# Chunked linear attention: triangular inverses by groups of four chunks, and two heads per product where masked scores meet v

## The edit

Sets have sizes 2, 2, 4, 4, 4, 4, 2, 2 chunks instead of twelve sets of 2. A set of 4 chunks has 128 systems, one on each partition: the elimination runs in place in t_pair over all rows (m = s rows instead of (s+1)//2), t_half is its scratch for products, and the store of the inverse is one DMA of whole partitions. Sets of 2 are computed as before. The scratch has two buffers of full size.

In the products scores x v and inverse x sum, one matmul takes two heads: the weights are 32 x 64 (64 x 32 for the inverse) and the moving side has 80 columns. x therefore lies in both banks of p0, the even head's rows beside the odd one's, and only the blocks of a head with itself are copied out: two copies on ScalarE for batch half 0, two on VectorE for batch half 1, into an x_sb whose other blocks stay zero. As x now uses the bank in which r is transposed, the wait for r_out goes ahead of the first product, and the transposes of r move ahead of the score products of the step. The rings a_t and n_t lose one buffer each.

```diff
-    RE, RA, RN, RK, RR, RV = 12, 11, 10, 12, 2, 2
+    RE, RA, RN, RK, RR, RV = 12, 10, 9, 12, 2, 2
-        SETS = NU // 2
+        SPLIT, WHOLE = 2, 4
+        SIZE = [SPLIT, SPLIT] + [WHOLE] * ((NC - 8) // WHOLE) + [SPLIT, SPLIT]
+        SETS = len(SIZE)
+        FIRST = [sum(SIZE[:g]) for g in range(SETS + 1)]
+        LOAD_AT = [max(FIRST[g + 1], FIRST[g - 2] + LAG - 1 if g >= 2 else 0) for g in range(SETS)]
+        def own(x, t, h2):
+            rows = slice(t * HP + h2 * C, t * HP + (h2 + 1) * C)
+            return x[rows].rearrange("p b (n x) d -> p b n x d", x=2)[:, :, :, h2]
...
@@ sync, the store of a set's inverse
+                    if SIZE[g] == WHOLE:
+                        sp.dma_start(in_scratch(t_pairs, g), t_pair[:, g % 2]).then_inc(t_out, 16)
...
@@ gpsimd
                 for s in range(1, C - 1):
-                    n, m = C - 1 - s, (s + 1) // 2
-                    p_v = prod[:, 0:m * n].rearrange("p (j t) -> p j t", t=n)
-                    pool.wait_ge(elim, done)
+                    n, m = C - 1 - s, (s + 1) // 2 if split else s
+                    p_v = part[:, 0:m * n].rearrange("p (j t) -> p j t", t=n)
+                    if done:
+                        pool.wait_ge(elim, done)
...
@@ scalar
-                    act.activation(x_sb[:].rearrange("p n d -> p (n d)"), p0[:, 0, 0:8 * D], ACT.Copy).then_inc(x_out, 1)
+                    for h2 in range(2):
+                        act.activation(own(x_sb[:], 0, h2), own(x_psum, 0, h2), ACT.Copy).then_inc(x_out, 1)
...
@@ vector
+                if c is not None:
+                    dve.wait_ge(x_full, c + 1)
+                    for h2 in range(2):
+                        dve.tensor_copy(own(x_sb[:], 1, h2), own(x_psum, 1, h2)).then_inc(x_moved, 1)
...
@@ tensor
+                    pe.wait_ge(r_out, 2 * min(max(s - R_LAG, 0), NU))
                     pe.wait_ge(v_in[c % RV], 64 * (c // RV + 1))
                     pe.wait_ge(n_done, 2 * units_of(c)[1] + 2)
-                    for h in range(H):
-                        uh = units_of(c)[h // 4]
+                    for n in range(PAIRS):
+                        uh, at = units_of(c)[n // 2], 2 * par + n % 2
                         for be, bi in SIDES:
-                            quad = slice((2 * be + bi) * C, (2 * be + bi + 1) * C)
                             rows = slice(be * HP, be * HP + C)
-                            pe.matmul(p0[quad, 0, h * D:(h + 1) * D], n_t[rows, uh % RN, par * 4 + h % 4, bi, :], vp[rows, c % RV, bi, h, 0:D],
-                                      start=h == 0, stop=False, skip_group_check=True)
+                            pe.matmul(p0[bi * HP:(bi + 1) * HP, be, n * 2 * D:(n + 1) * 2 * D],
+                                      n_t[rows, uh % RN, bi, at].rearrange("p x t -> p (x t)"), vp[rows, c % RV, bi, 2 * n:2 * n + 2, 0:D],
+                                      start=n == 0, stop=False, skip_group_check=True)
...
-                    pe.wait_ge(x_out, c + 1)
-                    pe.wait_ge(r_out, 2 * min(max(s - R_LAG, 0), NU))
+                    pe.wait_ge(x_out, 2 * c + 2)
+                    pe.wait_ge(x_moved, 2 * c + 2)
                     pe.wait_ge(t_in, T_IN[set_of(units_of(c)[0])[0] + 1])
-                    for h in range(H):
-                        g, at = set_of(units_of(c)[h // 4])
+                    for n in range(PAIRS):
                         for be, bi in SIDES:
-                            quad = slice((2 * be + bi) * C, (2 * be + bi + 1) * C)
-                            rows = slice(be * HP + C, be * HP + 2 * C)
-                            last = pe.matmul(p0[rows, bi, h * D:(h + 1) * D], t_sb[quad, g % 2, at, par, h % 4, :], x_sb[quad, h, :],
-                                             start=True, stop=True)
+                            rows = slice(bi * HP, (bi + 1) * HP)
+                            last = pe.matmul(p0[be * HP + C:be * HP + 2 * C, bi, n * 2 * D:(n + 1) * 2 * D],
+                                             t_sb[rows, c // 2 % 4, n // 2, be, par, n % 2, :], x_sb[rows, be, 2 * n:2 * n + 2, :], start=True, stop=True)
...
+                ur = unit(s - R_LAG)
+                if ur is not None:
+                    pe.wait_ge(r_in, 32 * (ur + 1))
+                    if u is not None:
+                        pe.wait_ge(a_scaled, u + 1)
+                    if c is not None:
+                        pe.wait_ge(z_added, c + 1)
+                    elif ur:
+                        pe.wait_ge(r_out, 2 * ur)
+                    transposes(p0[:, 1], [raw_r[:, 2 * h:2 * h + 2].rearrange("p x d -> p (x d)") for h in range(4)]).then_inc(r_full, 1)
                 if u is not None:
...
-                ur = unit(s - R_LAG)
...
-                    transposes(p0[:, 1], [raw_r[:, 2 * h:2 * h + 2].rearrange("p x d -> p (x d)") for h in range(4)]).then_inc(r_full, 1)
```

More of the change, by code:

```diff
@@ L42, in attention_memory @@
         t.a_t = sb("a_t", [P, RA, 4, 2, 2, C])
+        t.prod = sb("prod", [P, C * C // 8])
+        t.x_sb = sb("x_sb", [P, 2, H, D])
         t.kb_n = sb("kb_n", [P, RK, 2, 4, 2, D])
-        t.n_t = sb("n_t", [P, RN, 8, 2, C])
+        t.n_t = sb("n_t", [P, RN, 2, 4, 2, C])
         t.r_t = sb("r_t", [P, RR, 2, 4, 2, 2, 2, C])
-        t.t_sb = sb("t_sb", [P, 2, 2, 2, 4, C])
+        t.t_sb = sb("t_sb", [P, 4, 2, 2, 2, 2, C])
         t.t_half = sb("t_half", [P, 2, C // 2, C])
         t.vp = sb("vp", [P, RV, 2, H, HP])
-        t.x_sb = sb("x_sb", [P, H, D])
         t.z = sb("z", [P, 2, H, HP])
@@ L54, in attention_memory @@
         t.y_t = sb("y_t", [P, H, 2, 2 * C])
-        t.mask = sb("mask", [P, C])
-        t.e_inv = sb("e_inv", [P, 16])
         t.e_end = sb("e_end", [P, RE, 16])
-        t.ident = sb("ident", [P, P])
+        t.ident = on_stage(4 * RAW + 16 * C, [[1, P]])
+        t.mask = on_stage(4 * RAW + 16 * C + P, [[1, C]])
+        t.e_inv = on_stage(4 * RAW + 16 * C + P + C, [[1, 16]])
     return t
@@ L205, in attention_part, with counts @@
         y_out = sem("y_out")
-        SETS = NU // 2
[L207 to L213, removed]
+        SPLIT, WHOLE = 2, 4
+        SIZE = [SPLIT, SPLIT] + [WHOLE] * ((NC - 8) // WHOLE) + [SPLIT, SPLIT]
+        SETS = len(SIZE)
+        FIRST = [sum(SIZE[:g]) for g in range(SETS + 1)]
+        assert FIRST[SETS] == NC
+        def counts(split, whole):
+            return [sum(split if n == SPLIT else whole for n in SIZE[:g]) for g in range(SETS + 1)]
+        ELIM = counts(2 * (C - 2) + 4, 2 * (C - 2) + 1)
+        T_OUT = counts(32, 16)
+        M_IN = counts(32, 16)
+        T_IN = counts(64, 64)
+        m_more = nc.dram_tensor("m_more", tuple(m_dram.shape), F32, kind="Internal").ap()
+        t_more = nc.dram_tensor("t_more", tuple(t_dram.shape), F32, kind="Internal").ap()
+        m_pairs = [x.rearrange("n c s t -> (n c) s t") for x in (m_dram, m_more)]
+        t_pairs = [x.rearrange("n c s t -> (n c) s t") for x in (t_dram, t_more)]
         x_t = bass.AP(x_dram.tensor, x_dram.offset, ap=[[S * H * D, B], [S, H * D], [1, S]])
@@ L228, in set_of @@
         def set_of(u):
-            return u // 2, u % 2
-        def first_chunk(g):
-            return 2 * g
+            g = max(g for g in range(SETS) if FIRST[g] <= u)
+            return g, u - FIRST[g]
         def in_scratch(scratch, g):
-            return scratch[g % 2 * HP:g % 2 * HP + HP]
+            return scratch[g % 2][0:32 * SIZE[g]]
+        LOAD_AT = [max(FIRST[g + 1], FIRST[g - 2] + LAG - 1 if g >= 2 else 0) for g in range(SETS)]
         def last_use(u):
@@ L259, in attention_part @@
         SIDES = [(be, bi) for be in range(2) for bi in range(2)]
+        PAIRS = H // 2
+        x_psum = p0[:, :, 0:H * D].rearrange("p b (h d) -> p b h d", d=D)
+        def own(x, t, h2):
+            rows = slice(t * HP + h2 * C, t * HP + (h2 + 1) * C)
+            return x[rows].rearrange("p b (n x) d -> p b n x d", x=2)[:, :, :, h2]
         def load_half(eng, src, n, half, s):
@@ L326, in load_set @@
             def load_set(g):
-                sp.wait_ge(m_out, 64 * (g + 1))
+                sp.wait_ge(m_out, 64 * FIRST[g + 1])
+                if SIZE[g] == WHOLE:
+                    sp.dma_start(t_pair[:, g % 2], in_scratch(m_pairs, g)).then_inc(m_in, 16)
+                    return
                 for half in range(2):
@@ L337, in _ @@
                         sp.wait_ge(m_in, M_IN[g - 1])
[L338 to L341, removed]
+                    for be, bi in SIDES:
+                        n0 = bi * 16 * SIZE[g] + (2 * at + be) * 8
+                        sp.dma_start(in_scratch(m_pairs, g)[n0:n0 + 8].rearrange("n s t -> s n t"),
+                                     n_t[be * HP + C:be * HP + 2 * C, u % RN, bi].rearrange("p j x t -> p (j x) t")).then_inc(m_out, 16)
                     pair = u // 2 + 2
@@ L348, in _ @@
                         next_a(pair)
-                    if at == 1 and g < 2:
+                    if s == LOAD_AT[g]:
                         load_set(g)
```

(46 more changed lines are left out.)

9 lines of the change are left out of this document (1 added, 8 removed).

## What the kernel has to compute

```python
B, H, S, D = r.shape            # 4, 8, 768, 40
state = np.zeros((B, H, D, D), dtype=np.float32)
for t in range(S):
    y[:, :, t] = np.einsum('bhd,bhde->bhe', rt, state)
    Sa = np.einsum('bhde,bhe->bhd', state, at)
    state_decay = state * wt[:, :, None, :] - np.einsum('bhd,bhe->bhde', Sa, bt)
    state = state_decay + np.einsum('bhd,bhe->bhde', vt, kt)
x = attn_out.transpose(0, 2, 1, 3).reshape(B, S, H * D)
return _moe2_ref(x=_moe_ref(x=x, **moe), **moe2)
```

## Baseline

| what | us |
|---|---|
| timed runs, median of 3 | 857.72 (856.74 to 860.2) |
| span of the profiled execution | 854.3 |
| TensorE matmuls busy | 778.7 |
| VectorE busy | 509.4 |
| ScalarE busy | 387.6 |
| GpSimd busy | 363.5 |
| GpSimd, the elimination's multiplies and adds (360 of each) | 140.2 and 143.2 |
| elimination, start of the first and of the last multiply | 37.1 and 397.3 |
| matmuls with t_sb (one chunk's inverse times x), start of first and last | 74.6 and 422.4 |

### Profiler output for the unedited kernel

The page is one execution under the profiler, slowest core; times in us unless marked ns, Lnnn a source line. Parts: engine busy times, 40 slices in busy tenths (PEclk is TensorE's granted clock), DMA queues, the critical chain, the costliest instruction groups (busy, mean ns, idle before and its releaser), DMA issues.

```text
span 854.3 us, 30420 instructions
## 1 busy us (share of the span) xinstructions
PE 778.7 (91%) x13477; PEld 721.5 (84%) x13477; DVE 509.4 (60%) x754; ACT 387.6 (45%) x521; POOL 363.5 (43%) x815
## 2 busy tenths in 40 slices
PE   4869888888999997788799999999999999999998
PEld 4767777777888886777688999999999999999998
DVE  5987567556657653323258469633796247853485
ACT  2223433433344434343356267721777118661285
POOL 5288888888888888885002100112002120030200
PEclk9899999999999997889999999999999999999999
DMA  8999789587596644643251010100101001110001
GB/s 112 154 140 145 113 115 132 107 115 121 107 122 111 134 96 94 169 74 68 72 166 34 1 38 19 47 1 1 38 19 47 1 1 38 30 36 1 1 0 47
DMA packets 255326, 61.23 MB, mean 72 GB/s; under 512 B 245568, under 2 KB 250588, under 8 KB 255196
## 3 DMA queue, kind: packets, MB, share of 16 engines
q1 hardware_dynamic: 183548, 46.83, 29.4%
q10 hardware_dynamic: 71648, 12.46, 10.4%
HBM read 45.10 MB, written 14.16 MB: 69 GB/s over the span
## 4 chain that ended last, share of the span: by engine, by line
PE 80%; issue 6%; SPq 4%; DVE 3%; ACT 3%; DMA 2%; ACTq 1%; DVEq 0%
PE p L1069 42%; PE p L710 15%; PE p L872 4%; PE p L809 4%; PE p L819 3%; PE p L1161 3%; PE p L838 2%; SPq L288 2%; PE p L732 2%; PE p L776 2%; PE p L857 2%; PE p L796 1%; DMA stage<-in_w_dram 1%; ACT s_sb L491 1%; SPq L265 1%
## 5 line engine op out<-in xcount | busy, mean ns | idle before, releaser
L458 POOL TENSOR_TENSOR t_half<-t_half,prod 128x30 f32<-128x30 f32 (+4 forms) x360 | 143.2, 398 | 28.2
L455 POOL TENSOR_TENSOR prod<-t_half,t_pair 128x30 f32<-128x30 f32 (+4 forms) x360 | 140.2, 389 | 28.2
L1384 POOL TENSOR_TENSOR big<-stage,big 128x1024 fp32r<-128x1024 f32 x12 | 28.8, 2400 | 236.8 <-DVE stage L1324 236.8
L1069 PE MATMUL p<-xs,w 128*128 128x384 f32 x560 | 110.1, 335 | 0.0
L1069 PE MATMUL p<-wsg_hi,big 128*128 128x384 f32 x384 | 98.6, 335 | 1.9 <-ACT stage L1223 1.5
L1069 PEld LDWEIGHTS p<-xs,w 128*128 128x128 f32 x560 | 98.5, 188 | 0.3
L1069 PE MATMUL p<-wo,big 128*128 128x320 f32 x576 | 87.3, 309 | 0.0
L1069 PEld LDWEIGHTS p<-wo,big 128*128 128x128 f32 x576 | 85.3, 188 | 1.2 <-issue 1.2
L1069 PEld LDWEIGHTS p<-wsg_hi,big 128*128 128x128 f32 x384 | 69.5, 188 | 2.8 <-ACT stage L1223 2.2
L1394 POOL TENSOR_TENSOR tmp<-xs 128x768 f32<-128x768 f32 x8 | 14.6, 1850 | 118.0 <-DVE big L1288 118.0
L627 DVE TENSOR_TENSOR ar_sb<-p,mask 128x512 f32<-128x512 f32 x24 | 16.6, 691 | 70.5 <-PE p L809 70.5
(11 more groups left out here) (153 smaller groups left out, 1626.5 us busy)
## 6 DMA issues: line engine op xcount, KB each, us to landing
t_pair<-m_scratch SPq DMA_DIRECT2D x24, 256.0 KB, 4.3
vp<-in_v_dram ACTq DMA_DIRECT2D x96, 40.0 KB, 4.0
raw_r<-in_r_dram SPq DMA_DIRECT2D x48, 80.0 KB
x_scratch<-y_t ACTq DMA_DIRECT2D x48, 80.0 KB
out_dram<-stage SPq DMA_DIRECT2D x11, 320.0 KB, 2.3
m_scratch<-n_t SPq DMA_DIRECT2D x48, 64.0 KB, 3.1
t_scratch<-t_half SPq DMA_DIRECT2D x24, 128.0 KB
t_sb<-t_scratch SPq DMA_DIRECT2D x48, 64.0 KB
```

Source lines behind the costliest of these rows:

```text
L455: pool.tensor_tensor(p_v, mine[:, 0:m, s:s + 1].to_broadcast([P, m, n]), pivot[:, s:s + 1, s + 1:C].to_broadcast([P, m, n]), ALU.mult).the ...
L458: pool.tensor_tensor(mine[:, 0:m, s + 1:C], mine[:, 0:m, s + 1:C], p_v, ALU.add).then_inc(elim, 1)
L1069: last = pe.matmul(out_of(p, half), l, r, start=step == 0 and first, stop=step == steps - 1 and not part)
L1384: pool.tensor_tensor(dst, src, hi.bitcast(F32), ALU.subtract).then_inc(sem_, 1)
```

## Expected

TensorE was taken to set the pace, 15 us a step, with GpSimd just under it. Terms 4 (GpSimd) + 12 (products) + 2 (issue stalls) - 7 (r's copies) = 11 us less: 847 us, range 836 to 862.

## On the chip

The edit cost 2.6% of the run time.

| | median us | runs |
|---|---|---|
| before | 858.96 | 856.74 to 862.59, 4 runs |
| changed | 882.02 | 880.51 to 883.61, 4 runs |

The ratio is 1.0258, with a 95% interval of 1.0204 to 1.0313: 22 us slower, where 847 us was forecast. The span of the profiled execution is 878.8 us (its own time 880.82), 24.5 us more than before. The starts of the first product of a chunk in the timelines of the two kernels tell where it came from. "A chunk's first product" is masked scores times v.

A forecast was written before the change was run, and what follows sets the result against it.

The forecast's parts named there:

- What bounds the kernel: Between 75 and about 440 us: TensorE, busy 46.5 us of 50, sets 15 us a step; GpSimd, 42 of 50, just under.
- GpSimd's whole-set operations: Elimination of a four-chunk set: 60 operations near 560 ns each, with gaps about 38 us where two sets took 60.
- Seven last steps wait 1 us each for r's copies, 7 us back: In the seven last steps with an r, the first product waits about 1 us each for r's copies: 7 us lost.
- Two heads per matmul save 0.5 us a step, 12 us in all: Both products fall from 0.9 us a chunk each to 0.6 to 0.7: 12 us less over 24 chunks.
- Groups of four save perhaps 4 us: GpSimd leaves the edge of the path; perhaps 4 us saved in the last steps, where TensorE has less to do.
- The savings, 18 us in all: Forecast gains before the loss: 4 us from GpSimd, 12 from the two products, 2 from issue stalls.
- issue stalls: On TensorE, fewer instructions and small packets may give 2 us.
- The transposes of z hide the longer copies of x: x leaves PSUM in two copies of about 0.44 us where one did, beside two on VectorE; z's transposes hide most.
- The strongest way to the other side: Copies of x and wait for r's copies on the serial chain, 0.8 us each in 24 chunks: 866 us; slower 0.16.

## Afterwards

### Why the prediction was wrong

The forecast was 847 us, 11 us faster; the kernel took 882 us. The main cause is a wait. x took the second half of a PSUM buffer in which r is transposed, so the first product of each chunk (masked scores times v) has to wait until ScalarE has copied r out. Put on the old kernel with the change of order that came with it, this wait made it 3.4% (29 us) slower, the order without the wait 0.4%. Moving the first product behind the transposes of w, k, b and a, so that they cover the wait, brought the changed kernel back to 1.002 of the old one.

What the wait costs is only in small part idle time. In one profiled execution of each kernel, from chunk 0's first product to chunk 23's, the changed kernel took 23.1 us more: TensorE was idle 3.9 us longer and busy 19.2 us longer, although it ran 15% fewer matmuls. The idle time has gathered in front of one product (29.5 us of the 49.6 us, where it was 4.6 of 45.7), and the granted clock is 0.86 for 0.94. With the wait alone on the old kernel TensorE was idle 13.1 us and busy 21.2 us longer, at 0.87. The forecast had no term for this. That the longer busy time comes from the lower clock is read from the traces; no run holds the clock fixed.

Point by point:

- *What bounds the kernel.* TensorE sets the pace and GpSimd lies just under it: right. GpSimd's whole-set operations were forecast at 560 ns; the page has 562 ns for the multiplies and 571 ns for the adds.

```profile
L487 POOL TENSOR_TENSOR t_half<-t_pair 128x30 f32<-128x30 f32 (+14 forms) x120 | 67.5, 562 | 86.5 <-DMA t_pair<-m_more 48.2
...
L490 POOL TENSOR_TENSOR t_pair<-t_pair,t_half 128x30 f32<-128x30 f32 (+14 forms) x120 | 68.6, 571 | 9.4
```

- *Seven last steps wait 1 us each for r's copies, 7 us back; nothing in the steps before.* This is the step that failed, and by most. The forecast's 1 us is about what r's copies themselves take (1.2 us). But ScalarE works in order, and ahead of r's copies it has to copy the transposed v and issue four loads of v; together these took 2.8 us in one of the last steps, where TensorE stood idle for 3.0 us. In the seven last steps the first product was idle 14.3 us, 2.0 us each. And the forecast put nothing on the 16 steps before, and gave no reason; there the first product was idle 15.2 us in 11 waits, where it had been 2.9 us.
- *Two heads per matmul save 0.5 us a step, 12 us in all.* This failed too. In chunks that show no sign of the lower clock the two products take 0.78 and 0.76 us where they took 0.79 and 0.79: 1 us over 24 chunks. The forecast of 0.6 to 0.7 us does not follow from the row it was taken from either: 11.5 us for 320 matmuls with 64 moving columns are 36 ns each, 1.15 us for 32. With the wait covered and the copies of x taken away, the kernel was level with the old one (1.0000, 0.9974 to 1.0026).
- *Groups of four save perhaps 4 us.* They saved nothing measurable: alone on the old kernel 1.0026 (0.9986 to 1.0065), with a new wait of 6.2 us for the first set of four.
- *The savings, 18 us in all (the 12 and the 4 above, and 2 from issue stalls).* With the three costs of the change and none of its savings the old kernel was 4.8% slower, with the savings too 2.6%. The difference, about 19 us, is near the forecast, but that is luck: the products' own time hardly fell, and with the wait covered and the copies taken away the kernel was no faster than the old one, though of the three costs only the four stores (6 us alone) and part of the copies' time were left. Where the 19 us come from stays open.
- *The transposes of z hide the longer copies of x.* This failed too. The same split of the copies on the old kernel cost 1.5%, 13 us. A copy of 32 partitions takes 428 ns and one of 128 took 438, so two in a row double the time before x is out, and on ScalarE they push everything behind them.
- *Not in the forecast at all:* SyncE issues four stores for each unit where it issued two. Alone that cost the old kernel 0.7%, 6 us, and the first inverses came 4 us later.
- *The strongest way to the other side,* copies of x and of r on the serial chain in all 24 chunks, was the one that came true. Its price was 0.8 us a chunk, 19 us; the two measured alone cost 29 and 13 us, up to 1.7 us a chunk.

The costs measured alone (3.4%, 1.5%, 0.7%) add to 5.7%, together they cost 4.8%: each wait seems to hide part of another. The remedies did not add either. Covering the wait alone gave 2.4%, covering it and taking the copies away gave 2.6%.

The clock goes with these waits, and what it would give back by itself no run has separated. In the same stretch the granted clock was 0.94 before and 0.86 after; since TensorE runs at 2.4 or at 1.2 GHz, that is (1 - 0.94) x 2 x 345 = 41 us at the lower level before and 103 us after. The longer times of the same matmuls are put down to it: the first product of the old kernel took 1.29 us in some chunks for 0.79 in the others, that of the changed one 1.34 for 0.78. TensorE's busy time grew by 19 us.

The Trainium skill, page "TensorE: Matmul & The Clock Gate", section "HAM oscillation — how this bites in real kernels", counts half of the time at the lower level as lost. By that page's rule an estimate would be 31 us for the extra 62, more than the whole loss; TensorE's busy time grew by 19 us. The old matmuls with the wait put on them had the same low clock (0.86 from 45 to 480 us) as the changed kernel, so the fall comes with the wait and not with the wider matmuls. Raising the clock by work done twice in the gap (0.89) made the kernel another 11 us slower.

### What to carry to other kernels

When a change gives a buffer a second user, the wait that orders the two users has to be priced by the engine that ends it: add up what that in-order queue has to do first, DMA issues too, and ask it for every step. Then ask what the gap does to the clock: here most of the loss stood in the trace as slower instructions, and little as a longer gap. The work the waiting engine could do meanwhile is worth more than a faster copy; moving one block of independent transposes ahead of the waiting product recovered 20 of 22 us. Price a wider matmul by one of its own shape; here twice the columns took twice the time. And splitting a copy by partitions doubled it; taking the blocks apart with a mask in one instruction (821 ns) was 5 us better than the four copies.

### What the runs showed of the hardware

- DMA issues hold up the compute instructions behind them on ScalarE: from 80 to 440 us in the changed kernel four loads of v took 1.8 to 3.6 us to issue, and in one of the last steps the next copy started 0.1 us behind them. On SyncE, four stores took 2.1 us and two 1.1 us.
- In most chunks 32 recorded f32 matmuls with 80 moving columns (weights 32 x 64) took 0.78 us, and 64 with 40 columns (weights 32 x 32) 0.79 us: merging two heads saved nothing. With weights of 32 x 64 the 64 of 40 columns took 1.2 to 2.0 us; this form, in both products, cost 3% of the kernel.
- An ACTIVATE copy of 320 elements per partition took 427 ns for 32 partitions and 438 ns for 128.
- Costs in an in-order pipeline of four engines did not add: 3.4, 1.5 and 0.7% alone, 4.8% together.
